# First projection of a fused attention and feed-forward kernel by seven block products in place of eight

## The diff under test

K = 512 is cut in two halves (pairs 2i and 2i+1 of a batch), the tokens of a batch in two halves of 384, and the hidden features in eighths of 256, two tiles of 128. Over these 2x2x2 blocks the first projection is made by seven products of block sums in place of eight products of blocks. The sums of u and of w_ch1 are made in full float32 and then split in high and low parts, by GpSimd (for the last pair by VectorE and ScalarE). A step is now one eighth and one batch, 16 steps: 7 x 2 x 3 = 42 matmuls for the products and 8 x 2 x 3 = 48 for w_ch2, each of 384 columns. VectorE combines the products in PSUM by seven additions. The matmuls of step n's products stand between those of step n-1's w_ch2 parts. The loops of both projections and of the last stage are written out. The first block's shift is made by ScalarE, GpSimd and VectorE together, and the buffers are laid out anew.

```diff
-            def hidden(Q, blk, f, w1h, w1l):
-                g = FQ * (NBLK * Q + blk) + f
-                pe.wait_ge(hid_low, g + 1)
-                for kt in range(KT):
-                    for n, (w, x) in enumerate(((w1h, UH), (w1l, UH), (w1h, UL))):
-                        mm = pe.matmul(bank[4 + f % 2][:, 0:BLK], w[:, kt, f * P:(f + 1) * P],
-                                       x[:, kt, ds(blk * BLK, BLK)],
-                                       start=kt == 0 and n == 0, stop=kt == KT - 1 and n == 2)
-                mm.then_inc(hid_done, 1)
...
+        PRODUCTS = ((0, 0), (1, 1), (4, 4), (5, 5), (3, 3), (2, 6), (6, 2))
+        def product_bank(n, k):
+            return bank[(4, 5, 0, 1, 2, 3, 4)[k] if n == 0 else (4, 5, 6, 7, 4, 6, 7)[k]][:, 0:HALF]
...
+            def product(n, k):
+                e, b = STEPS[n]
+                weights, values = PRODUCTS[k]
+                if k == 0:
+                    pe.wait_ge(split_w, 2 * e + 1)
+                    if n == 0:
+                        pe.wait_ge(u_made, 2)
+                    elif n == 1:
+                        pe.wait_ge(u_made, 4)
+                        pe.wait_ge(t_step, 5)
+                        pe.wait_ge(hid_low, 4)
+                    else:
+                        pe.wait_ge(hid_low, 4 * n - 2)
...
+                for i in range(2):
+                    for s, (wp, xp) in enumerate(((0, 0), (1, 0), (0, 1))):
+                        mm = pe.matmul(product_bank(n, k), w1[e % 2][:, weights, wp, i, :], u[b][i][:, values, xp, :],
+                                       start=i == 0 and s == 0, stop=i == 1 and s == 2)
+                mm.then_inc(product_done, 1)
+            def part(n, k):
...
+                if d == 0:
+                    pe.wait_ge(hid_low, 4 * n + 3 + half)
+                if m >= 4:
+                    pe.wait_ge(part_added, m - 3)
+                for f in range(2):
+                    for s, (wp, xp) in enumerate(((0, 0), (1, 0), (0, 1))):
+                        mm = pe.matmul(bank[m % 4][:, 0:HALF], w2[e % 2][:, f, wp, d * P:(d + 1) * P],
+                                       hid[:, n % 2, f, half, xp, :], start=f == 0 and s == 0, stop=f == 1 and s == 2)
+                mm.then_inc(part_done, 1)
...
+            for n in range(2, NS):
+                product(n, 0)
+                product(n, 1)
+                part(n - 1, 0)
+                part(n - 1, 1)
+                product(n, 2)
+                part(n - 1, 2)
+                product(n, 3)
+                product(n, 4)
+                part(n - 1, 3)
+                part(n - 1, 4)
+                product(n, 5)
+                product(n, 6)
+                part(n - 1, 5)
+                part(n - 1, 6)
+                part(n - 1, 7)
+            for k in range(PARTS):
+                part(NS - 1, k)
```

VectorE in a step (ScalarE copies the first product to `crosses[:, 0]` and writes the four high parts between these):

```diff
+            for n in range(2, NS):
+                sum_first(n)
+                add_part(n - 1, 0)
+                low_first(n)
+                add_part(n - 1, 1)
+                cross_second(n)
+                add_part(n - 1, 2)
+                cross_third(n)
+                cross_fourth(n)
+                sum_fourth(n)
+                add_part(n - 1, 3)
+                low_fourth(n)
+                add_part(n - 1, 4)
+                sum_third(n)
+                sum_second(n)
+                low_third(n)
+                add_part(n - 1, 5)
+                low_second(n)
+                add_part(n - 1, 6)
+                add_part(n - 1, 7)
```

GpSimd, the sums of u and of w_ch1 and where they stand in its queue:

```diff
+            def even_parts(p):
...
+                less(full[:, 3, 1, :], y_slice(p, 1), y_slice(p, 0), u_early)
+                high(x[:, 0, 0, :], y_slice(p, 0), u_step)
+                pool.wait_ge(u_step, done + 1)
+                less(x[:, 0, 1, :], y_slice(p, 0), x[:, 0, 0, :].bitcast(F32), u_step)
+            def odd_parts(p):
...
+                less(full[:, 4, 1, :], y_slice(p, 1), full[:, 3, 1, :], u_step)
+                less(full[:, 5, 1, :], y_slice(p, 1), y_slice(p - 1, 1), u_step)
+                high(x[:, 1:3, 0, :], both_halves(p), u_step)
...
+                less(full[:, 6, 1, :], y_slice(p, 0), full[:, 4, 1, :], u_step)
...
+                less(x[:, 1:3, 1, :], both_halves(p), x[:, 1:3, 0, :].bitcast(F32), u_step)
...
+                high(x[:, 3:7, 0, :], full[:, 3:7, 1, :], u_step)
...
+                less(x[:, 3:7, 1, :], full[:, 3:7, 1, :], x[:, 3:7, 0, :].bitcast(F32), u_step)
...
+            def split_columns(e, raw):
...
+                pool.tensor_tensor(full[:, 3, 1, :, :], r[:, 0, 1], r[:, 1, 1], ALU.add).then_inc(weight_step, 1)
+                less(full[:, 5, 1, :, :], r[:, 0, 0], r[:, 0, 1], weight_step)
+                high(w[:, 0:2, 0, :, :], r[:, :, 0], weight_step)
...
                 for p in range(PAIRS):
                     if p + 2 < PAIRS:
                         prepare_pair(p + 2)
-                    for half in range(2):
-                        if p >= 1:
-                            split_u(p - 1, half)
-                        if p == PAIRS - 2:
-                            split_piece(p + half)
-                    for k in {2: (0,), 3: (1,), 4: (2, 3), 5: (4, 5)}.get(p, ()):
-                        split_piece(k)
+                    if p % 2:
+                        even_parts(p - 1)
+                    elif p:
+                        odd_parts(p - 1)
+                    if p == 3:
...
+                        split_columns(0, first_raw1)
+                    if p == 5:
...
+                        split_rows(0, first_raw2)
```

More of the change, by code:

```diff
@@ L139, in block_kernel @@
[L139 to L151, removed]
@@ L165, in block_kernel, with weight_slot @@
[L165 to L170, removed]
+        w1, w1_full, w2 = [None, None], [None, None], [None, None]
+        def weight_slot(region, i):
+            w1[i], w1_full[i] = region.split(f"w1_{i}", [P, 7, 2, 2, P])
+            w2[i] = region(f"w2_{i}", [P, 2, 2, DM], F32R)
+        slot0_at = fixed.at
+        region = Region(slot0_at)
+        weight_slot(region, 0)
+        u1_at = region.at
@@ L172, in block_kernel @@
+        u1_parts = [region.split(f"u1_{i}", [P, 7, 2, HALF]) for i in range(2)]
+        u0_at = region.at
+        u0_parts = [region.split(f"u0_{i}", [P, 7, 2, HALF]) for i in range(2)]
+        u = [[x for x, _ in parts] for parts in (u0_parts, u1_parts)]
+        u_full = [[x for _, x in parts] for parts in (u0_parts, u1_parts)]
+        shared_at = region.at
+        region = Region(u1_at)
         reach = region("reach", [P, 2 * WIN])
@@ L203, in block_kernel @@
         dense_pt = region("dense_pt", [P, S])
-        end = max(end, region.at)
-        assert end <= nc.sbuf_usable_end, (end, nc.sbuf_usable_end)
+        shared_end = max(shared_end, region.at)
+        region = Region(shared_at)
+        raw_at = region.at
+        raw1 = [region(f"raw1_{i}", [P, KT, EF]) for i in range(2)]
+        raw2 = [region(f"raw2_{i}", [P, 2, DM]) for i in range(2)]
+        slot1_at = region.at
+        weight_slot(region, 1)
+        hidden_at = region.at
+        hid = region("hid", [P, 2, 2, 2, 2, HALF], F32R)
+        crosses = region("crosses", [P, 3, HALF])
+        WR, WR_full = region.split("WR", [P, 2, KT, DM])
+        shared_end = max(shared_end, region.at)
+        region = Region(raw_at)
+        XR, XR_full = region.split("XR", [P, 2, KT, BLK])
+        assert region.at <= slot1_at
+        xk_parts = [Region(at).split(f"xk{i}", [P, 2, KT, BLK]) for i, at in enumerate((slot0_at, slot1_at))]
+        xk, xk_full = [x for x, _ in xk_parts], [x for _, x in xk_parts]
+        region = Region(u0_at)
+        wk_parts = [region.split(f"WK{i}", [P, 2, KT, QF]) for i in range(2)]
+        xk_here = region("xk_here", [P, KT, BLK])
+        ahead = region("ahead", [P, BLK])
+        assert region.at <= shared_at
+        region = Region(u1_at)
+        wv_parts = [region.split(f"WV{i}", [P, 2, FT2 // 2, DM]) for i in range(2)]
+        WK, WV = [w for w, _ in wk_parts], [w for w, _ in wv_parts]
+        k_relu = region("k_relu", [P, 2, BLK])
+        k_square = region("k_square", [P, 2, BLK])
+        assert region.at <= u0_at
+        region = Region(hidden_at)
+        HH = region("HH", [P, 2, BLK], F32R)
+        HL = region("HL", [P, 2, BLK], F32R)
+        gate = region("gate", [P, TPB, DM])
+        result = region("result", [P, TPB, DM])
+        assert region.at <= hidden_at + 4 * 16 * HALF
+        region = Region(shared_end)
+        Y = region("Y", [P, KT, TOK + 1])
+        assert region.at <= nc.sbuf_usable_end, (region.at, nc.sbuf_usable_end)
         psum = ctx.enter_context(nc.psum_tensor("psum", [P, 8, 512], F32))
@@ L608, in project @@
[L608 to L635, removed]
@@ new lines, in _ @@
+            final_pair = PAIRS - 1
+            product(0, 0)
+            product(0, 1)
+            mixing(final_pair, 0)
+            product(0, 2)
+            product(0, 3)
+            mixing(final_pair, 1)
+            product(0, 4)
```

(160 more changed lines are left out.)

462 lines of the change are left out of this document (278 added, 184 removed).

## The program it belongs to

```python
# batch 2, 8 heads, 768 tokens, head 64; all in float32
def _attn_ref(q, k, v, n_global, n_local):
    scores = scale * np.matmul(q, k.transpose(0, 1, 3, 2)) + bias   # kept: 8 global keys, 96 local ones
    ...
    return np.matmul(a, v)

def _moe_ref(x, U, V, w_ch1, w_ch2):
    h = x.transpose(0, 2, 1) @ U @ V
    u = x + h.transpose(0, 2, 1)
    ch = np.maximum(u @ w_ch1, 0.0) @ w_ch2
    return u + ch

def _moe2_ref(x, mu_k, mu_r, w_k, w_v, w_r):
    xk = mu_k * x + (1.0 - mu_k) * x_prev
    xr = mu_r * x + (1.0 - mu_r) * x_prev
    k = np.maximum(xk @ w_k, 0.0)
    v = k * k @ w_v
    r = 1.0 / (1.0 + np.exp(-(xr @ w_r)))
    return r * v
```

## The kernel as it stood

| | |
|---|---|
| time, median of 3 runs | 516.27 us (514.84 to 516.5) |
| span of the profiled execution | 513.0 us |
| TensorE busy, matmul | 501.4 us (98%), granted clock at full speed in all slices |
| TensorE busy, weight load | 414.3 us (81%) |
| VectorE, ScalarE, GpSimd busy | 182.4, 131.5, 241.9 us |
| matmuls of `hidden` and `project` (L603, L615) | 6 x 192 = 1,152, of 512 columns, 0.389 us each by their records |
| VectorE add to Y, 128x512 (L1026) | 0.692 us each, 48 of them |
| GpSimd high copy of u, 128x384 (L1119) | 0.511 us each, 16 of them |
| GpSimd low part of w, 128x2048 (L1146) | 4.616 us each |
| attention | to about 76 us, then the projections to about 340 us, then the last stage |

### Profiler output for the unedited kernel

The page is one execution under the profiler, slowest core; times in us unless marked ns, Lnnn a source line. Parts: engine busy times, 40 slices in busy tenths (PEclk is TensorE's granted clock), DMA queues, the critical chain, the costliest instruction groups (busy, mean ns, idle before and its releaser), DMA issues.

```text
span 513.0 us, 9448 instructions
## 1 busy us (share of the span) xinstructions
PE 501.4 (98%) x3682; PEld 414.3 (81%) x3682; DVE 182.4 (36%) x477; ACT 131.5 (26%) x354; POOL 241.9 (47%) x234
## 2 busy tenths in 40 slices
PE   7799999999999999999999999999999999999997
PEld 5687787788888888888888888888888888888885
DVE  6787783131221313313133131320444243432223
ACT  5888793100101100011100101021312132212220
POOL 4146783191027000199400929971999489950000
PEclk9999999999999999999999999999999999999999
DMA  7888772022003100034400000000000200020002
GB/s 272 273 264 260 275 254 100 1 82 82 0 1 105 58 0 0 1 86 160 163 0 0 1 1 0 0 0 1 0 0 1 82 0 0 0 82 0 0 0 82
DMA packets 15343, 34.48 MB, mean 67 GB/s; under 512 B 1488, under 2 KB 1872, under 8 KB 15312
## 3 DMA queue, kind: packets, MB, share of 16 engines
q1 hardware_dynamic: 14448, 32.22, 18.7%
q10 hardware_dynamic: 864, 1.84, 1.0%
HBM read 30.91 MB, written 3.15 MB: 66 GB/s over the span
## 4 chain that ended last, share of the span: by engine, by line
PE 95%; issue 1%; DMA 1%; DVE 1%; ACT 1%; POOL 0%; ACTq 0%; POOLq 0%
PE psum L615 26%; PE psum L603 25%; PE psum L668 13%; PE psum L659 13%; PE psum L683 6%; PE psum L446 3%; PE psum L484 3%; PE psum L460 2%; PE psum L492 1%; PE psum L476 1%; PE psum L499 1%; DMA k_in<-in_k 1%; PE psum L507 1%; POOL dist L1096 0%; ACT probs L714 0%
## 5 line engine op out<-in xcount | busy, mean ns | idle before, releaser
L1017 DVE SCALAR_TENSOR_TENSOR HL<-psum,HH 128x512 fp32r<-128x512 f32 x48 | 33.2, 692 | 172.4 <-ACT HH L803 172.4
L803 ACT ACTIVATE HH<-psum 128x512 fp32r<-128x512 f32 x48 | 28.8, 599 | 229.5 <-PE psum L603 229.5
L615 PE MATMUL psum<-HH,w2h 128*128 128x512 f32 x192 | 75.1, 391 | 0.0
L603 PE MATMUL psum<-UH,w1h 128*128 (+1 forms) x192 | 74.8, 390 | 0.0
L615 PE MATMUL psum<-HH,w2l 128*128 128x512 f32 x192 | 74.7, 389 | 0.0
L615 PE MATMUL psum<-HL,w2h 128*128 128x512 f32 x192 | 74.7, 389 | 0.0
L603 PE MATMUL psum<-UL,w1h 128*128 (+1 forms) x192 | 74.7, 389 | 0.0
L603 PE MATMUL psum<-UH,w1l 128*128 (+1 forms) x192 | 74.7, 389 | 0.0
L1144 POOL TENSOR_SCALAR w1h<-raw 128x2048 fp32r<-128x2048 f32 x4 | 7.7, 1928 | 118.2 <-PE psum L615 118.2
L1055 DVE TENSOR_TENSOR k_square<-k_relu 128x512 f32<-128x512 f32 x24 | 23.9, 997 | 66.6 <-ACT k_relu L828 66.5
L714 ACT ACTIVATE probs<-probs,neg_max 128x192 f32<-128x192 f32 x96 | 42.5, 444 | 10.6 <-DVE neg_max L909 9.4
(11 more groups left out here) (121 smaller groups left out, 859.2 us busy)
## 6 DMA issues: line engine op xcount, KB each, us to landing
v_in<-in_v SPq DMA_DIRECT2D x16, 384.0 KB, 4.7
raw<-in_moe_w_ch SPq DMA_DIRECT2D x6, 1024.0 KB, 5.0
v_rest<-in_v_rest SPq DMA_DIRECT2D x8, 384.0 KB, 3.9
k_in<-in_k SPq DMA_DIRECT2D x6, 512.0 KB, 5.5
out<-result SPq DMA_DIRECT2D x12, 256.0 KB, 2.1
q_in<-in_q SPq DMA_DIRECT2D x6, 384.0 KB, 3.9
raw<-in_moe_w_ch SPq DMA_DIRECT2D x8, 256.0 KB, 4.4
raw<-in_moe_w_v SPq DMA_DIRECT2D x2, 1024.0 KB, 5.2
```

The costliest lines, as they stand in the source:

```text
L603: mm = pe.matmul(bank[4 + f % 2][:, 0:BLK], w[:, kt, f * P:(f + 1) * P], x[:, kt, ds(blk * BLK, BLK)], start=kt == 0 and n == 0, stop=kt = ...
L615: mm = pe.matmul(bank[d][:, 0:BLK], w[:, f, d * P:(d + 1) * P], x[:, f % 2, :], start=f == 0 and n == 0, stop=f == FQ - 1 and n == 2)
L803: act.activation(HH[:, f % 2, :], bank[4 + f % 2][:, 0:BLK], ACT.Relu).then_inc(hid_high, 1)
L1017: dve.scalar_tensor_tensor(out=HL[:, f % 2, :], in0=bank[4 + f % 2][:, 0:BLK], scalar=0.0, in1=HH[:, f % 2, :].bitcast(F32), op0=ALU.max, ...
```

## Forecast, written ahead of the run

TensorE was taken to bound the projections, and GpSimd's queue to lengthen attention: 516.3 - 11.5 + 4.7 + 3 + 0.5 = 513 us, likeliest 512.5, range 507 to 520.

## Timing with the edit

New time over old: 1.0236, so slower.

The kernel with seven products takes 527.55 us (median of 4 runs, 526.92 to 528.36), the kernel before 515.56 us (514.8 to 516.5): a ratio of 1.0236, 95% interval 1.0192 to 1.028. The change makes the kernel 12 us slower. 512.5 us was forecast, in a range of 507 to 520. All times are of executions in the faster of two states that executions come in; one run of a later set (514.22 us) was in the slower and is left out.

What follows compares the result with a forecast made beforehand.

Steps and rivals of the forecast that it cites:

- the gate's start after the last step perhaps 0.5: Passage from projections to last stage: the gate's start after the last step adds perhaps 0.5 us.
- 4.7 forecast: Attention: GpSimd's parts and block sums precede later query scalings; last scaling ends near 72.3, making attention 4.7 us longer.
- -11.5 + 3: Projections: 1,440 shorter matmuls save 11.5 us; the unfilled first step and last pair's block sums add about 3.
- The strongest rival: Projections: one array's weight loads go back to back at 188 ns; stage 270.7 us, kernel about 534; slower overall 0.19.
- The forecast's ground against it: Warm-up: load records last 331 ns, yet 18 matmuls, at a slow clock, started every 0.22 us, so loads overlap.

Runs made afterwards that it cites:

- junction mended: Changed kernel with early release, w_v's copies ahead of VectorE's operations and subtractions behind, halves of w_v waited for one by one; attention unchanged: 512.91 us, ratio 0.995.

## Review

### Why the forecast was wrong, and what it had right

**The main cause.** The change moved the first block's keys input to VectorE and left GpSimd's split of w_v beside it, at the one place where TensorE goes from the projections to the last stage. There TensorE stood still for 11.4 us and ran the next 24 matmuls at a lowered clock (8.05 us in place of 5.64). The last stage took 180.7 us in place of 166.6. With this junction mended and nothing else the kernel took 512.9 us: 14.6 us less, and faster than the kernel before (a ratio of 0.995, interval 0.992 to 0.998), with a last stage of 166.7 us.

**The step that failed: the forecast gave the passage to the last stage one term, "the gate's start after the last step perhaps 0.5", with no working behind it. It measured 14.1 us.** Gate matmuls did start on time. But the forecast looked at the start only. It has no term for the twelve operations that make the first block's keys input, which the change put on VectorE, nor for what waits behind them. Two things made them dear:

- The operations took 15.5 us. They shared the time with GpSimd's 15 us of work on w_v. With GpSimd held back by one wait they took 6.5 us (0.68, 0.36 and 0.62 us each in place of 1.87, 1.43 and 0.62, the last four being alone in both), and the kernel took 9.7 us less. A mean from the trace of before would have been a price for neither case: VectorE's subtraction of 512 columns took 0.69 to 1.75 us there (L1059, 0.96 in the mean), with GpSimd busy in the same stage. The Trainium skill, SBUF — State Buffer, "Who interferes with whom", says that an operation of VectorE with two SBUF inputs contends with one of GpSimd that reads SBUF, and that in a two-port mode, which a copy or cast can enter, whoever issues first has the shared ports for the whole instruction. The traces agree in size: VectorE's short operations were stretched to 1.4 to 1.9 us beside GpSimd instructions of 1.0 to 2.6 us. GpSimd was held up too, two copies took 2.92 us in place of 2.06. That the ports are what the two engines share, no run here shows by itself; that GpSimd beside it is the cause, the one moved wait shows.
- The gate could not go on without VectorE. A signal that frees the result slots stood behind the twelve operations in VectorE's queue, and ScalarE may write no gate tile before it. Gate matmuls fill two banks, so the third tile waits for ScalarE. With the signal ahead of the operations the gate ran through, but the keys then waited 7.7 us for the same chain, and the clock fell again: only 3.1 us came back. The place of the signal made the wait start 5.4 us earlier; the length of the chain made it long. Neither edit alone removes it: with GpSimd held back but the signal where it was, 2.4 us of the gate's wait stayed.

**The clock.** The forecast has no price for idle time beyond its length. Here TensorE stood idle from 350.1 us, and the granted clock was 0.50 of full speed over 358 to 366 us, that is 1.2 GHz of the two levels: 24 matmuls took 2.4 us longer. With GpSimd held back the idle time at this place was 2.4 us, and the clock stayed at 1.00. In the first step of the projections TensorE waited 2.4 us in five traces: in four of them the clock fell to 0.50 and the next 24 matmuls of 384 columns took 5.8 to 6.0 us, and in the fifth (the junction mended alone) it stayed at 1.00 and they took 4.42. So the price of a wait of this length was over half as much again, or nothing, at the same place in the program; what decides is not shown.

**Attention: right in mechanism, 0.9 us short, and partly lucky.** GpSimd's queue was added up from single operations (0.935 us for a subtract of 384 columns, and so on) to 36 us from 36.2 us on, so that the last query scaling would end near 72.3 us. It ended at 73.3, and attention grew by 5.6 us for 4.7 forecast. GpSimd's busy time on this chain was indeed 36 us, but two other terms nearly cancelled: the chain began at 33.9 us, 2.3 earlier than assumed, and held 3.5 us of idle time, waiting for the second pair's result, that the forecast did not have. That the order of the queue is the cause, and not only its length, is shown by moving two pieces of work in it: with the first weights' block sums in GpSimd's idle stretch, and the fourth pair's behind the last scaling, attention ended between 82.1 and 83.4 us in four traces, where it ended between 87.8 and 89.0 in the five without these moves and at 82.2 in the kernel before. Moving the weights' sums alone gained nothing in the total, 528.0 us: VectorE's sums of the last pair then waited 0.6 us for GpSimd and took 1.2 us longer beside it.

**The projections: right within 1 us.** Forecast -11.5 + 3, measured -7.5. A matmul of 384 columns costs 0.1733 us, exactly 0.16 + 0.0133 from the rows of before, and the wait of the first step's part was 2.4 us plus 1.4 us of slow clock, 3.8 us for the 3 forecast. The strongest rival, weight loads of 188 ns that set the pace, was wrong: matmuls start every 173 ns. The forecast's ground against it holds only in part: the warm-up's loads, of 331 ns each, do overlap, but the trace grants these matmuls a clock of 1.00, so that they ran "at a slow clock" is not shown. Doing one product twice cost 17.3 us, so TensorE, and not VectorE's 19 operations, sets the length of a step.

**The best version.** With the junction mended and GpSimd's attention queue in another order the kernel took 508.75 us, 1.4% faster than the kernel before (interval 0.75% to 2.0%), and in a second set of runs 510.75 us (1.2%, interval 0.6% to 1.8%). The saving in the projections was there all the time, 7.5 us; the change as made gave back 5.6 us ahead of them and 14.1 behind.

### What to carry to other kernels

When a change moves work to another engine, follow the junction to the next stage one queue at a time: who signals the next stage, and what stands ahead of that signal. Price an operation of VectorE on SBUF from rows in which GpSimd did what it will do beside it; alone and beside GpSimd differed here by a factor of up to 4 (0.36 and 1.43 us for the cast of 128x512). And a saving on the bounding engine is safe only once the waits at both of its ends have been looked up.

### What the runs showed of the hardware that was not expected

- VectorE's cast of 128x512 from SBUF to SBUF took 0.36 us alone and 1.43 us beside GpSimd; the fused multiply and add 0.68 and 1.87 us. VectorE's adds of a PSUM and an SBUF operand took 0.56 us for 384 columns also while GpSimd worked on weights (342 to 345 us of the changed kernel's trace).
- The fixed cost of a matmul's start is the same, 0.0133 us, at 512 and at 384 columns of this four-byte type. The Trainium skill, TensorE: Matmul & The Clock Gate, "Wait — 56ns, not 53.3ns?", states about 2.5 ns for back-to-back matmuls; the traces of both kernels differ from that, and no run here shows why.
- Removing waits does not make every term add: the kernel with the early signal, GpSimd held back and the weights' block sums moved (516.3 us) left 2.4 us of idle 68 us after the place that was mended, because GpSimd's queue had been handed the delay. With w_v's copies made before the wait this idle time was gone.
- The same wait had two prices. After 2.4 us of idle time, 24 matmuls of 384 columns took 4.42 us at a granted clock of 1.00 in one trace and 5.8 to 6.0 us, at 0.50 for part of them, in four others.
